# Attention scores of a head pair as one full-array product with a block-diagonal key matrix

### Which function is being tuned?

```python
# q, k, v: 8 batches x 8 heads x 576 x 64;  w_in 512 x 2048, w_out 2048 x 512
k_p = k.reshape(B, H, 72, 8, D).mean(axis=3)
v_p = v.reshape(B, H, 72, 8, D).mean(axis=3)
scores = scale * np.matmul(q, k_p.transpose(0, 1, 3, 2))
scores = scores - np.max(scores, axis=-1, keepdims=True)
attn = np.exp(scores)
attn = attn / (np.sum(attn, axis=-1, keepdims=True) + 1e-09)
x = np.matmul(attn, v_p)                  # then to 4608 tokens x 512
h = x @ w_in;    x = (h - np.tanh(h)) @ w_out
h = x @ w_in2;   x = (h * np.cos(h)) @ w_out2
```

### What was edited?

`kx` becomes 144 columns wide for each pair of heads: the keys of the first head fill columns 0 to 71 on partitions 0 to 63, those of the second head columns 72 to 143 on partitions 64 to 127, and the rest is zero. A score unit is then four matmuls with all 128 rows of `q` for 128 queries as the stationary operand and 144 moving columns, in place of 16 matmuls of 64x64 stationary and 72 moving columns. The scores of a unit lie in the same two banks of PSUM, 288 columns in each, with the heads in another order. GpSimd places the keys with two operations of 64 partitions instead of one of 128, and zeroes `kx` once at the start; for the first batch VectorE pools the keys into `k_sum` and ScalarE copies them to their places. The products with the values stay on 64x64 tiles.

```diff
@@ -99,7 +99,7 @@
         y_stage = sb("y_stage", [P, KB, TOK])
 
 
-        kx = sb("kx", [P, PAIRS, SP])
+        kx = sb("kx", [P, PAIRS, 2 * SP])
 
         v_main = sb("v_main", [P, SIDE, DH])
         v_rest = sb("v_rest", [P, SIDE, DH])
@@ -189,6 +189,7 @@
         x_stored = [sem(f"x_stored{i}") for i in range(2)]
         first_loaded = [sem(f"first_loaded{i}") for i in range(3)]
         first_summed = sem("first_summed")
+        first_placed = sem("first_placed")
 
         block = ctx.enter_context(nc.Block())
 
@@ -493,9 +494,12 @@
             def spread_out(b):
 
                 pool.wait_ge(scores_done, UNITS * b)
-                pool.tensor_tensor(kx[:, :, :], k_sum, ones[:, :, :].broadcast_to([P, PAIRS, SP]), ALU.mult
-                                   ).then_inc(kx_ready, 1)
-                pool.wait_ge(kx_ready, b)
+                for hh in range(2):
+                    rows = slice(hh * DH, (hh + 1) * DH)
+                    pool.tensor_tensor(kx[rows, :, hh * SP:(hh + 1) * SP], k_sum[rows, :, :],
+                                       ones[rows, :, :].broadcast_to([DH, PAIRS, SP]), ALU.mult
+                                       ).then_inc(kx_ready, 1)
+                pool.wait_ge(kx_ready, 2 * b)
                 pool.wait_ge(pv_done, products(b - 1, UNITS - 1))
                 pool.tensor_tensor(v_main[:, :, :], v_sum, ones[:, :, :].broadcast_to([P, SIDE, DH]), ALU.mult
                                    ).then_inc(v_placed, 1)
@@ -514,6 +518,8 @@
 
             def prepare(b):
 
+                if isinstance(b, int) and b == 1:
+                    pool.wait_ge(first_placed, 2)
                 for half in range(2):
                     pool.wait_ge(kv_loaded, 16 * (6 * (b - 1) + half + 1))
                     kr = kv_raw[:, 0:HALF * SEQ].rearrange("p (k q) -> p k q", q=POOL)
@@ -532,6 +538,7 @@
             pool.memset(in_head[:, :, :], 1.0).then_inc(zeroed, 1)
             pool.memset(ones[:, :, :], 1.0).then_inc(zeroed, 1)
             pool.memset(rest_raw[:, :], 0.0).then_inc(zeroed, 1)
+            pool.memset(kx[:, :, :], 0.0).then_inc(zeroed, 1)
             for s in range(4):
                 pool.memset(parted[s][:, SIDE * P:BLOCKS * P], 0.0).then_inc(zeroed, 1)
             pool.wait_ge(zeroed, 2)
@@ -598,9 +605,9 @@
                 loaded, count = q_count(b, u)
                 pe.wait_ge(loaded, 16 * count)
                 if isinstance(b, int) and b == 0:
-                    pe.wait_ge(first_summed, 2)
+                    pe.wait_ge(first_placed, 2)
                 else:
-                    pe.wait_ge(kx_ready, b)
+                    pe.wait_ge(kx_ready, 2 * b)
                 if not (isinstance(b, int) and b == 0) and u % 2 == 1:
                     pe.wait_ge(turned_copied, m)
                 elif not isinstance(m, int) or m > KB:
@@ -609,13 +616,9 @@
                     pe.wait_ge(x_split, 1)
                 pe.sem_inc(scores_begun, 1)
                 for j in range(PAIRS):
-                    for hh in range(2):
-                        rows, at = slice(hh * DH, (hh + 1) * DH), hh * 512 + j * SP
-                        for th in range(2):
-                            lo = j * P + th * MAIN
-                            last = pe.matmul(att_ps[s][th * MAIN:(th + 1) * MAIN, at:at + SP],
-                                             q_place(b, u)[rows, lo:lo + MAIN], kx[rows, j, :],
-                                             start=True, stop=True)
+                    at = j // HALF * 512 + j % HALF * 2 * SP
+                    last = pe.matmul(att_ps[s][:, at:at + 2 * SP], q_place(b, u)[:, j * P:(j + 1) * P], kx[:, j, :],
+                                     start=True, stop=True)
                 last.then_inc(scores_done, 1)
 
             def turn(m, s=0):
@@ -774,9 +777,9 @@
 
                 act.wait_ge(max_ready, m + 1)
                 for h in range(HEADS):
-                    at, slot = (h % 2) * 512 + (h // 2) * SP, (h % 2) * PAIRS + h // 2
+                    at = h // SIDE * 512 + h % SIDE * SP
                     last = act.activation(probs[s][:, h * SP:(h + 1) * SP], att_ps[s][:, at:at + SP], ACT.Exp,
-                                          bias=small[:, s, 1, slot:slot + 1], scale=SCALE,
+                                          bias=small[:, s, 1, h:h + 1], scale=SCALE,
                                           accum_out=small[:, s, 2, h:h + 1])
                 last.then_inc(exp_done, 1)
 
@@ -839,8 +842,12 @@
                         exps(m)
                 drain_y(t)
 
-            act.wait_ge(zeroed, 4)
+            act.wait_ge(zeroed, 5)
             act.activation(table[:, :], ones[:, 0, :], ACT.Exp)
+            act.wait_ge(first_summed, 2)
+            for hh in range(2):
+                rows = slice(hh * DH, (hh + 1) * DH)
+                act.copy(kx[rows, :, hh * SP:(hh + 1) * SP], k_sum[rows, :, :]).then_inc(first_placed, 1)
             exps(0, 0)
             exps(1, 1)
             copy_turned(0, 0)
@@ -1000,7 +1007,7 @@
 
             for part in range(2):
                 dve.wait_ge(first_loaded[part], 16)
-                dve.tensor_reduce(kx[:, part * HALF:(part + 1) * HALF, :].rearrange("p j k -> p (j k)"),
+                dve.tensor_reduce(k_sum[:, part * HALF:(part + 1) * HALF, :].rearrange("p j k -> p (j k)"),
                                   first_k[part][:, 0:HALF * SEQ].rearrange("p (k q) -> p k q", q=POOL),
                                   AX.X, ALU.add).then_inc(first_summed, 1)
             find_max(0, 0)
@@ -1008,7 +1015,7 @@
             dve.tensor_reduce(v_main[:, 0:HALF, :], v_first[:, 0:HALF, :].rearrange("p i (q d) -> p i d q", q=POOL),
                               AX.X, ALU.add).then_inc(first_summed, 1)
             find_max(1, 1)
-            dve.wait_ge(zeroed, 8)
+            dve.wait_ge(zeroed, 9)
             normalise(0, 0)
             find_max(2, 2)
             normalise(1, 1)
```

### Where does the old version spend its time?

How to read it: one execution, slowest core, us unless ns; L and a number is a source line. 1 busy time by engine, 2 the same in 40 slices (tenths; PEclk the granted TensorE clock), 3 DMA queues, 4 the chain that set the end, 5 groups by cost and what they waited for, 6 DMA issues and landing times.

```text
span 1707.4 us, 26495 instructions
## 1 busy us (share of the span) xinstructions
PE 1683.0 (99%) x9250; PEld 1371.4 (80%) x9250; DVE 1157.7 (68%) x1981; ACT 885.6 (52%) x2079; POOL 117.3 (7%) x151
## 2 busy tenths in 40 slices
PE   6899999999999999999999999999999999999999
PEld 5678777787877778788888888888888888888887
DVE  6876666676666666565788676667676666676665
ACT  6677666666756666664666343434343434333333
POOL 3411202021120200000000000000000000000000
PEclk8999999999999999999999999999999999999999
DMA  7523223130321311020233010101000000101000
GB/s 201 164 78 112 54 67 97 43 98 22 111 52 60 102 43 47 20 90 1 87 99 112 1 50 1 50 0 45 5 33 16 23 26 9 40 0 49 0 25 25
DMA packets 91801, 91.99 MB, mean 54 GB/s; under 512 B 9824, under 2 KB 61024, under 8 KB 91744
## 3 DMA queue, kind: packets, MB, share of 16 engines
q1 hardware_dynamic: 85696, 86.53, 16.8%
q10 hardware_dynamic: 6048, 4.72, 0.9%
HBM read 63.96 MB, written 27.26 MB: 53 GB/s over the span
## 4 chain that ended last, share of the span: by engine, by line
PE 97%; DVE 1%; ACT 1%; DMA 1%; issue 0%; SPq 0%
PE y_ps L588 46%; PE h_ps L572 46%; PE unit_ps L658 2%; PE unit_ps L616 1%; PE unit_ps L625 1%; DMA v_first<-v 1%; PE unit_ps L642 0%; PE y_ps L642 0%; ACT arena L778 0%; ACT x_raw L778 0%; DVE w_in_lo L885 0%; DVE v_main L1008 0%; DVE w_out_lo L887 0%; DVE small L945 0%; PE y_ps L625 0%
## 5 line engine op out<-in xcount | busy, mean ns | idle before, releaser
L572 PE MATMUL h_ps<-x_hi,w_in_hi 128*128 128x512 f32 x1152 | 455.3, 395 | 1.5 <-DVE x_lo L971 1.4
L572 PE MATMUL h_ps<-x_hi,w_in_lo 128*128 128x512 f32 x1152 | 449.1, 390 | 0.0
L572 PE MATMUL h_ps<-x_lo,w_in_hi 128*128 128x512 f32 x1152 | 449.1, 390 | 0.0
L572 PEld LDWEIGHTS h_ps<-x_hi,w_in_hi 128*128 128x128 f32 x1152 | 216.4, 188 | 51.1 <-issue 5.6
L572 PEld LDWEIGHTS h_ps<-x_hi,w_in_lo 128*128 128x128 f32 x1152 | 216.6, 188 | 46.3
L572 PEld LDWEIGHTS h_ps<-x_lo,w_in_hi 128*128 128x128 f32 x1152 | 216.7, 188 | 43.5
L762 ACT ACTIVATE temps<-temps 128x512 f32<-128x512 f32 x144 | 91.2, 633 | 285.6 <-DVE temps L936 285.6
L908 DVE TENSOR_TENSOR temps<-temps,h_ps 128x512 f32<-128x512 f32 x144 | 99.0, 687 | 202.5 <-ACT temps L748 202.4
L588 PE MATMUL y_ps<-g_hi,w_out_hi 128*128 128x512 f32 x576 | 229.5, 399 | 0.0
L588 PE MATMUL y_ps<-g_lo,w_out_hi 128*128 128x512 f32 x576 | 225.7, 392 | 0.0
L588 PE MATMUL y_ps<-g_hi,w_out_lo 128*128 128x512 f32 x576 | 224.8, 390 | 0.0
(11 more groups left out here) (136 smaller groups left out, 2110.5 us busy)
## 6 DMA issues: line engine op xcount, KB each, us to landing
arena<-q_t SPq DMA_DIRECT2D x38, 256.0 KB, 3.5
y_t<-y_stage SPq DMA_DIRECT2D x36, 256.0 KB, 2.2
x_raw<-y_t SPq DMA_DIRECT2D x36, 256.0 KB, 3.8
out<-y_stage SPq DMA_DIRECT2D x36, 256.0 KB, 2.2
arena<-k_t SPq DMA_DIRECT2D x15, 576.0 KB, 4.1
x_raw<-x_t SPq DMA_DIRECT2D x32, 256.0 KB, 3.8
arena<-v SPq DMA_DIRECT2D x28, 256.0 KB, 3.9
arena<-w_in SPq DMA_DIRECT2D x16, 256.0 KB, 2.9
```

Source lines behind the costliest of these rows:

```text
L572: last = pe.matmul(h_ps[:, c % 2, :], w[:, c, k, :], x[:, k, :], start=(k == 0 and i == 0), stop=(k == KB - 1 and i == 2))
```

### How long did it take before?

| | |
|---|---|
| time before, median of 3 (lowest to highest) | 1710.51 us (1710.15 to 1712.06) |
| the profiled execution's own time | 1709.1 us |
| its span in the profile | 1707.4 us |
| TensorE matmuls busy (PE) | 1683.0 us, 99% |
| VectorE (DVE) / ScalarE (ACT) / GpSimd (POOL) busy | 68% / 52% / 7% |
| share of TensorE in the chain that ended last | 97% |
| mean granted TensorE clock | 0.993 |

### Faster or slower?

The edit hardly moved the run time (+0.28%).

The changed kernel takes 1714.92 us (median of 12 runs, 1712.47 to 1717.65) against 1710.26 us (12 runs beside them, 1706.69 to 1712.67): ratio 1.0028, 95% interval 1.0019 to 1.0037, so 3.2 to 6.3 us slower. The forecast was 17.7 us slower.

A forecast was written before the change was run, and what follows sets the result against it. TensorE was taken to bound the kernel from the first chunk to the end (97% of the chain of waits). 1710.5 + 17 (35 score units, 0.48 us more each) + 0.7 (first batch) = 1728 us; range 1718 to 1743.

The forecast's parts named there:

- direction, place and column rate: Score units on TensorE: paid in full 35 times, full array no faster than 1.67 ns a column, 0.48 us more a unit.
- The rate of 0.42 ns a column: Rival for the score units: 64x64 tiles don't overlap, full array streams at 0.42 ns; 0.69 us a unit, 1702 us; no chance given.
- the 0.45 us that don't depend on columns: Part of a tiled score unit's 0.93 us on TensorE left beside its columns, expected to stay about the same.
- Four large weight loads instead of 16 small ones should leave the 0.45 us about as it is: Score unit's weight loads on TensorE: column-independent part stays about 0.45 us, so a unit costs 1.41 us.
- its 0.7 us for the start: First batch: late third and fourth score units at the lower clock, made longer, delay the transposes; 0.7 us added.
- if the weight loads hide: Lower end of the forecast, for the score units' weight loads on TensorE: 1718 us.
- GpSimd's extra operation has chunks of slack: Key placing on GpSimd: the added operation has chunks of slack; no time was added for it.

### Why the kernel got slower, and by a quarter of the forecast

**The main cause of the outcome.** Two effects on TensorE, the engine that sets the end, nearly cancel in each score unit. The block-diagonal matrix streams 4 x 144 columns through the full array where four tiles side by side streamed 4 x 72 each; with a column at 1.67 ns that is 0.96 us for 0.48, 0.48 us lost. But the unit no longer leaves the full array for 64x64 tiles and returns: what of it doesn't depend on columns fell from 0.45 to 0.05 us, 0.40 us won. By the traces a unit costs 1.01 us instead of 0.93, a batch of five 100.24 us instead of 99.80, and 35 units make 3.1 us of the measured 4.7 (interval 3.2 to 6.3). The rest isn't accounted for.

**Right: direction, place and column rate.** The forecast said that TensorE pays a score unit in full, in program order, and that the full array streams f32 no faster than each of four tiles does. Shown: with 288 columns a product instead of 144, and the same four weight blocks, a unit's products took 1.94 us instead of 0.98, 0.96 us for 576 more columns, 1.67 ns each. The rate of 0.42 ns a column, the way in which the kernel would have become faster, is refuted by the same run. The Trainium skill, "FP8 and Floating Point Precision", section "TensorE Precision Notes", counts four passes of the array for true f32. The trace agrees roughly in the rate: 1.67 ns a column, 4.0 cycles at the granted clock of 1.0 (2.4 GHz), is 3.8 times the 0.44 ns of the network's fp32r products (2.72 us for twelve of 512 columns). It doesn't show the passes: it records two matmuls and two weight loads for a product, not four.

**Wrong: the 0.45 us that don't depend on columns.** The step that failed is "Four large weight loads instead of 16 small ones should leave the 0.45 us about as it is". It measured 0.05 us (1.01 less 0.96). The forecast had found the 0.45 us from two tiled groups, scores of 72 columns and values of 256; both had 16 products and both went to tiles and back, so they couldn't tell a cost for each product from a cost for each visit. Issuing every tile product of the kernel before twice told it: 16 more products and their loads added 0.50 us a unit, about what their columns alone take (0.48), so the rest is paid once for a visit. Putting two of the four pairs of the changed kernel back on tiles brought 0.40 us of it back: 1.12 us a unit, of which 0.72 are columns. It isn't the step from the network's fp32r products to plain f32 either, since the changed unit makes that step too and keeps only 0.05 us. In the trace 0.18 us of the 0.45 lie in the unit itself (0.66 less 0.48) and 0.27 in the twelve matmuls behind it; weight loading is idle for 0.35 us ahead of a tiled group, part of it while the last matmul before is still running. The Trainium skill, "TensorEngine Tiling (Array Packing)", section "Key Properties", says that changing the tiling mode drains the engine. The idle weight loading is in keeping with that; the drain itself is seen in no row. The price here is 0.40 to 0.47 us for there and back.

With the term at its measured size the sum of the forecast is 35 x (0.96 + 0.05 - 0.93) = 2.8 us for the woven units instead of 17, and with its 0.7 us for the start 3.5 us. That is inside the interval, but partly by luck, since no more than 0.33 us of the 0.7 are left when the first chunk starts (below).

The lower bound of the forecast, 1718 us "if the weight loads hide", doesn't follow from its own terms. 1718 less 1710.5 and 0.7 leaves 0.19 us a unit, a unit of 1.12 us, and so still 0.16 us beside the 0.96 of the columns. With all of the 0.45 us gone the sum gives 0.03 us a unit and 1712 us, and a range down to there would have held the measured 1714.92. What went wasn't loads that hide, though, but the visit to the tiles.

**The changed unit is bound by its columns, but only just.** With eight products of 72 columns in place of four of 144, the same columns took 1.74 us instead of 0.98, 16 matmuls 0.109 us apart: the least time for a 128x128 weight load and its matmul, most likely that of the load. At 144 columns the matmuls come 0.12 us apart, a margin of a tenth.

**Wrong: "GpSimd's extra operation has chunks of slack".** From the second woven batch on it holds: there the changed kernel's two operations begin at 135.66 us, right after a batch's last scores, and the next scores come at 158.82. It doesn't hold for the first. In the kernel before, GpSimd places those keys (start us, us, instruction, in the timeline) until 53.46 us, and TensorE's first woven unit starts at 53.56:

```profile
52.79 0.67 POOL L496 TENSOR_TENSOR kx<-arena,ones 128x288 f32<-128x288 f32 x1
```

In the changed kernel two operations of half the partitions last until 53.90 us, and the unit starts at 54.00:

```profile
52.50 1.40 POOL L499 TENSOR_TENSOR kx<-arena,ones 64x288 f32<-64x288 f32 x2
```

Half the partitions didn't make the operation shorter, so the placing is 0.73 us longer and TensorE waits for its end. The unit starts only 0.44 us later, since the placing began 0.29 us earlier. How much of this the kernel pays isn't shown: GpSimd places these keys when it has pooled what its transfers bring, and over the traces of all seven kernels the first woven unit starts anywhere from 51.77 us (288 columns a product) to 56.72 us (72 columns), both with the new placing. TensorE's wait, 4.5 us before and 4.1 after, the chain of waits calls only "issue". The clock then adds to it. Busy time in the windows of that stretch (us, PE busy with count, granted clock, DMA share, GB/s), before:

```profile
50.00:54.00 4.00, 0.44 (x27) 1.00 0.06 13
54.00:58.00 4.00, 4.00 (x29) 0.57 0.59 173
58.00:62.00 4.00, 4.00 (x19) 1.00 0.52 176
```

and after:

```profile
50.00:54.00 4.00, 0.00 (x1) 0.84 0.07 17
54.00:58.00 4.00, 4.00 (x13) 0.50 0.08 19
58.00:62.00 4.00, 4.00 (x15) 0.81 0.98 323
```

In both, the granted clock falls to 0.50 (1.2 GHz) around the end of the idle stretch. Read in windows of 1 us it is there from 55 to 57 us before and from 53 to 59 us after, and the unit and the twelve matmuls behind it take 0.86 + 4.38 us before and 2.26 + 4.33 us after. With the placing alone, and so the same operations on GpSimd, the two pieces took 1.02 + 4.22 us, so how long the clock stays low isn't put down to the change.

**What stays open.** The time beyond the 3.1 us, 1.6 us by the medians and anything from 0.1 to 3.2 by the interval, isn't settled. With the new key matrix and all of its placing, but the products left on tiles, the kernel took 1710.44 us against 1710.00, interval 0.9 us less to 2.2 more. That bounds the placing and doesn't resolve it. The two profiled spans differ by 7.5 us, of which 3.2 lie ahead of the first woven pair of value units, at 88.33 and 91.53 us, 3.0 between there and the last values of the attention at 744.96 and 751.20, and 1.3 behind them, where both kernels do the same. The middle is the 0.088 us a unit.

Of the 3.2 us, 1.8 are there when the slow stretch of the clock is over (the transposes at 64.26 and 66.06 us). The other 1.4 come just ahead of the value units, where the chain of the changed kernel leaves TensorE for VectorE:

```profile
74.82 0.99 PE unit_ps L620 x8
...
87.35 1.11 DVE g_lo L905
...
88.51 3.02 PE y_ps L595 x12
91.53 1.89 PE unit_ps L661 x32
```

Two operations of VectorE took 1.79 and 1.56 us there, where most of their kind take about 0.7. In the other traces with the new placing TensorE's pieces follow each other through that stretch, so this isn't put down to the change.

The forecast added 0.7 us because longer score units in the first batch would delay the transposes behind them. That is seen at its place, but little of it is left. The transposes start at 20.35 instead of 18.38 us, but 1.23 us of that is the third unit starting at 16.17 instead of 14.94, when the transfer of its queries had landed; over the seven traces that start lies between 14.37 and 16.17 us. The two units last from 16.17 to 20.35 us, and from 14.94 they would have ended at 19.12, so the longer units make some 0.7 us there (an estimate from these rows). When the first chunk's matmuls start, 0.33 us are left of all of it (45.32 for 44.99).

### What carries over to other kernels?

A short group of tiled products between full-array matmuls paid here for its columns, 0.48 us, and once for the visit, for going from the full array to tiles and back, 0.45 us. Filling the array with zeros at twice the columns therefore came out almost even. By the same numbers it would win in a shorter group and lose more in a longer one; no run shows either. To split a group's cost into a part by columns, by product and by visit, compare groups that differ in each of the three; two groups with the same number of products leave the last two as one. An operation with slack in the steady state may have none in the first round, where nothing runs ahead of it.

### What did the runs show of the hardware?

- A visit to 64x64 tiles between full-array matmuls costs 0.40 to 0.47 us at the granted clock of 1.0, whether 8, 16 or 32 products are issued in it (1.12 - 0.72, 0.93 - 0.48 and 1.43 - 0.96 us give 0.40, 0.45 and 0.47).
- A plain f32 product shows as two weight loads and two matmuls; in the full array with 144 columns the matmuls come 0.12 us apart, with 288 columns 0.24, and with 72 not 0.06 but 0.109 us, probably the time of a load.
- GpSimd's tensor_tensor takes the same time on 64 partitions as on 128: 0.67 us for 288 f32 elements a partition either way.
